# Spare matrix turns during the key maximum, a weight loaded last and split between squares, and a softmax normalised in a later product

### Which function is being tuned?

```python
def sm(a, b):
    s = scale * (a @ b.transpose(0, 2, 1))
    s = s - s.max(-1, keepdims=True)
    e = np.exp(s)
    return e / (e.sum(-1, keepdims=True) + 1e-09)
a2k = sm(agents, k)
agent_v = a2k @ v
q2a = sm(q, agents)
x = q2a @ agent_v

h = x @ w_in                                   # first layer
g = np.where(h >= 1, h, np.where(h <= -1, 0.0, (h + 1) ** 2 / 4))
y = g @ w_out

h2 = y @ w_in2                                 # second layer
r = np.maximum(h2, 0.0)
out = (s * (r * r) + b) @ w_out2
```

### What was edited?

Ten turns of the identity (products whose result nobody reads) are put on PE between the last key scores and the turn of the late maximum. The load of the second output weight moves from behind the eighth value block to the end of the queue, and its split on POOL is cut into 16 pieces of 128 columns, one behind each of the squares 6 to 21. The key softmax is no longer normalised in the fold of the two groups: the fold uses only the factor and constants, the sums are turned into a column by one product with `ones`, and the reciprocal is multiplied in where M is rounded and split. In this, the spreads of the two sums over all rows fall away, and the second chunk's maximum and the sums on DVE change their order. The core of the diff (declarations and counts of the constants left out):

```diff
@@ -424,14 +428,13 @@
                 sp.dma_start(kv_ring[:, n], v[:, n * KV_COLS:(n + 1) * KV_COLS]).then_inc(v_loaded[n], 16)
                 if n == 5:
                     load_q(1, 1)
-                if n == 7:
-                    sp.wait_ge(w_out1_split, 1)
-                    sp.dma_start(w_stage[0][:], w_out2).then_inc(w_out2_loaded, 16)
             sp.dma_start(v_last_sb[:], v_last).then_inc(v_loaded[KV_BLOCKS], 16)
 
             split = m_parts[KEPT - 1].stop
             sp.dma_start(w_in1_sb[:, 0:split], w_in1[:, 0:split]).then_inc(w_in1_first_loaded, 16)
             sp.dma_start(w_in1_sb[:, split:D_FF], w_in1[:, split:D_FF]).then_inc(w_in1_loaded, 16)
+            sp.wait_ge(w_out1_split, 1)
+            sp.dma_start(w_stage[0][:], w_out2).then_inc(w_out2_loaded, 16)
             for slot in range(IO_RING):
                 sp.sem_inc(out_slot_free[slot], 16)
 
@@ -507,9 +510,10 @@
                 pe.matmul(top_banks[n][:, 0:n_agents], a_tops[:, n:n + 1].to_broadcast([n_agents, 128]), ident[0:n_agents, 0:n_agents],
                           start=True, stop=True).then_inc(a_max_spread, 1)
 
-            def spread_sum(n):
-                pe.wait_ge(a_sum_ready, n + 1)
-                pe.matmul(sum_spread(n), ones[:], a_sum[:, n], start=True, stop=True).then_inc(a_sum_spread, 1)
+            def turn_total():
+
+                pe.wait_ge(a_total_ready, 1)
+                pe.matmul(total_turned(), a_total[:, 0:ROWS], ones[:, 0:2], start=True, stop=True).then_inc(a_total_turned, 1)
 
             def weigh_v(n):
                 rows = block_rows(n)
@@ -525,7 +529,8 @@
 
             def fold_values(n):
 
-                pe.wait_ge(a_fold_ready, n + 1)
+                pe.wait_ge(a_fold_ready, 1)
+                pe.wait_ge(halves_ready, 2)
                 pe.wait_ge(a_values_kept[n], 2)
                 mm = pe.matmul(h1_ps[0][:, 0:ROWS], a_values[0:ROWS, n], a_fold[0:ROWS, n, 0:ROWS], start=(n == 0), stop=(n == 1))
                 if n == 1:
@@ -540,6 +545,7 @@
                     turn_max(0)
                 if g + 1 == groups_until(EARLY + 2):
                     spread_max(0)
+            keep_awake(10)
             turn_max(1)
 
             for n in range(BLOCKS):
@@ -549,16 +555,14 @@
                     pe.wait_ge(a_top_ready, 2)
                     score_q(0, 0, 0)
                 if n == EARLY + 2:
-                    pe.wait_ge(consts_ready, 9)
+                    pe.wait_ge(consts_ready, 10)
                     turn_probs(0)
                 if n == KV_BLOCKS - 2:
-                    spread_sum(0)
                     score_q(1, 1, 0)
-                if n == KV_BLOCKS - 1:
-                    spread_sum(1)
                 weigh_v(n)
             for n in range(2):
                 fold_values(n)
+            turn_total()
             turn_probs(1)
 
             pe.wait_ge(agent_v_t_ready, 1)
@@ -634,7 +638,7 @@
                         if f == 0:
                             pe.wait_ge(y_split, i)
                         if isinstance(i, int) and n == 0:
-                            pe.wait_ge(w2_split, 1)
+                            pe.wait_ge(w_in2_split, 1)
 
                         at_least(pe, relu2_ready, n - H2_BANKS + 1)
                         if isinstance(n, int) and n < H2_BANKS:
@@ -666,7 +670,7 @@
 
                             at_least(pe, out_ready, i - 1)
                         if isinstance(i, int) and n == 0:
-                            pe.wait_ge(w2_split, 2)
+                            pe.wait_ge(w_out2_split, TILES)
                             pe.wait_ge(bias_ready, 1)
                         pe.wait_ge(g2_split, n + 1)
                         slot = place % SPLIT_RING
@@ -695,7 +699,7 @@
                 act.wait_ge(a_shifted, n + 1)
                 nc.scalar.activation(block_scores(n), block_scores(n), ACT.Exp, scale=SCALE).then_inc(a_exp_ready, 1)
 
-            act.wait_ge(consts_ready, 9)
+            act.wait_ge(consts_ready, 10)
             for n in range(BLOCKS):
                 for g in range(groups_until(n - 1) if n else 0, groups_until(n)):
                     keep_scores(g)
@@ -730,7 +734,8 @@
 
             def round_m(n):
                 act.wait_ge(m_ready, n + 1)
-                nc.scalar.copy(m_hi[:, m_parts[n]], m_out(n)).then_inc(m_hi_ready, 1)
+                act.wait_ge(a_recip_ready, 1)
+                nc.scalar.activation(m_hi[:, m_parts[n]], m_out(n), ACT.Copy, scale=a_recip[:]).then_inc(m_hi_ready, 1)
 
             for n in range(KEPT):
                 round_m(n)
@@ -873,8 +878,11 @@
                 dve.wait_ge(a_block_sum, EARLY if n == 0 else BLOCKS)
                 nc.vector.tensor_reduce(a_sum[:, n], subs(sum_by_tile(n), n_agents).rearrange("p t a -> p a t"), AX.X, ALU.add).then_inc(a_sum_ready, 1)
 
-            dve.wait_ge(consts_ready, 9)
+            dve.wait_ge(consts_ready, 10)
             nc.vector.tensor_tensor(halves[:], ident[0:ROWS, 0:n_agents], ident[0:ROWS, LOW:ROWS], ALU.add).then_inc(halves_ready, 1)
+            dve.wait_ge(halves_ready, 1)
+            nc.vector.tensor_copy(subs(a_fold[:, 1], LOW)[:, :, 0:n_agents],
+                                  halves[:].rearrange("p (t a) -> p t a", t=1).to_broadcast([ROWS, 2, n_agents])).then_inc(halves_ready, 1)
             for n in range(EARLY):
                 max_block(n)
             merge_max(0)
@@ -908,43 +916,44 @@
                     invert_q(0)
                     scale_q(0)
             merge_sum(0)
-            for n in range(EARLY, BLOCKS):
+            dve.wait_ge(a_factor_ready, 1)
+            nc.vector.tensor_tensor(subs(a_fold[:, 0], LOW)[:, :, 0:n_agents],
+                                    halves[:].rearrange("p (t a) -> p t a", t=1).to_broadcast([ROWS, 2, n_agents]),
+                                    a_factor[0:ROWS].rearrange("p (t a) -> p t a", t=1).to_broadcast([ROWS, 2, n_agents]),
+                                    ALU.mult).then_inc(a_fold_ready, 1)
+            dve.wait_ge(a_sum_ready, 1)
+            nc.vector.tensor_tensor(a_scaled[:], a_sum[:, 0], a_factor[:], ALU.mult).then_inc(a_scaled_ready, 1)
+            for n in range(EARLY, BLOCKS - 1):
                 sum_block(n)
-            merge_sum(1)
             max_q(1)
             shift_q(1)
-
-
-            dve.wait_ge(a_factor_ready, 1)
-            dve.wait_ge(a_sum_spread, 1)
-            nc.vector.tensor_tensor(a_scaled[:], sum_spread(0), a_factor[:], ALU.mult).then_inc(a_scaled_ready, 1)
+            sum_block(BLOCKS - 1)
+            merge_sum(1)
             dve.wait_ge(a_scaled_ready, 1)
-            dve.wait_ge(a_sum_spread, 2)
-            nc.vector.scalar_tensor_tensor(a_denom[:], sum_spread(1), SUM_GUARD, a_scaled[:], ALU.add, ALU.add).then_inc(a_denom_ready, 1)
-            dve.wait_ge(a_denom_ready, 1)
-            nc.vector.reciprocal(a_recip[:], a_denom[:]).then_inc(a_recip_ready, 1)
-            dve.wait_ge(a_recip_ready, 1)
-            nc.vector.tensor_tensor(a_weight[:], a_factor[:], a_recip[:], ALU.mult).then_inc(a_weight_ready, 1)
-            dve.wait_ge(a_weight_ready, 1)
-            dve.wait_ge(halves_ready, 1)
-            for n, weight in enumerate((a_weight, a_recip)):
-                nc.vector.tensor_tensor(subs(a_fold[:, n], LOW)[:, :, 0:n_agents],
-                                        halves[:].rearrange("p (t a) -> p t a", t=1).to_broadcast([ROWS, 2, n_agents]),
-                                        weight[0:ROWS].rearrange("p (t a) -> p t a", t=1).to_broadcast([ROWS, 2, n_agents]),
-                                        ALU.mult).then_inc(a_fold_ready, 1)
-            sum_q(1)
-            invert_q(1)
-            scale_q(1)
+            dve.wait_ge(a_sum_ready, 2)
+            nc.vector.tensor_tensor(subs(a_total[:], LOW)[:, :, 0:n_agents],
+                                    a_sum[:, 1:2].to_broadcast([128, 2, n_agents]),
+                                    a_scaled[:].rearrange("p (t a) -> p t a", t=1).to_broadcast([128, 2, n_agents]),
+                                    ALU.add).then_inc(a_total_ready, 1)
 
 
             dve.wait_ge(v_used, BLOCKS)
             nc.vector.tensor_copy(a_values[half_rows(0), 1], value_banks[1][half_rows(0), 0:C]).then_inc(a_values_kept[1], 1)
             dve.wait_ge(agent_v_summed, 1)
             nc.vector.tensor_copy(agent_v_t[:], h1_ps[0][:, 0:ROWS]).then_inc(agent_v_t_ready, 1)
+            dve.wait_ge(a_total_turned, 1)
+            nc.vector.tensor_scalar(a_denom[:], total_turned()[:, 0:1], SUM_GUARD, 0.0, ALU.add, ALU.add).then_inc(a_denom_ready, 1)
+            dve.wait_ge(a_denom_ready, 1)
+            nc.vector.reciprocal(a_recip[:], a_denom[:]).then_inc(a_recip_ready, 1)
+            dve.wait_ge(a_recip_ready, 1)
+            sum_q(1)
+            invert_q(1)
+            scale_q(1)
 
             def split_m(n):
                 dve.wait_ge(m_hi_ready, n + 1)
```

(38 more changed lines are left out.)

### What did one profiled run look like?

How to read it: one execution, slowest core, us unless ns; L and a number is a source line. 1 busy time by engine, 2 the same in 40 slices (tenths; PEclk the granted TensorE clock), 3 DMA queues, 4 the chain that set the end, 5 groups by cost and what they waited for, 6 DMA issues and landing times.

```text
span 1097.1 us, 16823 instructions
## 1 busy us (share of the span) xinstructions
PE 1081.7 (99%) x5353; PEld 901.3 (82%) x5353; DVE 910.9 (83%) x1461; ACT 926.3 (84%) x1748; POOL 839.1 (76%) x1222
## 2 busy tenths in 40 slices
PE   8899999999999999999999999999999999999998
PEld 7767888888888888888888888888888888888886
DVE  4688888888888888888888888888888888888876
ACT  3387888888888888888888888888889889888887
POOL 1677888888888888888888888888888888888850
PEclk9899999999999999999999999999999999999999
DMA  9700000000000000000000000000000000000000
GB/s 360 300 1 1 1 20 19 1 20 20 1 20 19 1 20 20 1 20 19 1 20 20 1 19 20 1 20 20 1 19 20 1 20 19 1 19 10 1 10 18
DMA packets 12152, 30.86 MB, mean 28 GB/s; under 512 B 1600, under 2 KB 8224, under 8 KB 11680
## 3 DMA queue, kind: packets, MB, share of 16 engines
q1 hardware_dynamic: 12064, 29.80, 7.7%
HBM read 23.40 MB, written 6.39 MB: 27 GB/s over the span
## 4 chain that ended last, share of the span: by engine, by line
PE 96%; DVE 2%; ACT 1%; DMA 1%; issue 0%; POOL 0%; SPq 0%; ACTq 0%; DVEq 0%; POOLq 0%
PE ps_y L606 8%; PE ps_h L645 8%; PE ps_h L647 8%; PE ps_o L674 8%; PE ps_o L676 8%; PE ps_h L646 8%; PE ps_o L675 8%; PE ps_h L624 8%; PE ps_y L608 8%; PE ps_h L625 8%; PE ps_y L607 8%; PE ps_job L468 2%; PE ps_h L493 1%; PE ps_job L476 1%; PE ps_y L521 1%; DMA sb_kv_ring<-in_k 1%
## 5 line engine op out<-in xcount | busy, mean ns | idle before, releaser
L1104 POOL TENSOR_TENSOR sb_g_lo<-sb_square,sb_g_hi 128x500 fp32r<-128x500 f32 x376 | 479.9, 1276 | 31.3
L972 DVE SCALAR_TENSOR_TENSOR ps_h<-sb_square,ps_h 128x500 f32<-128x500 f32 (+1 forms) x400 | 271.9, 680 | 117.4 <-ACT sb_square L746 115.6
L754 ACT ACTIVATE sb_g_hi<-ps_h 128x500 fp32r<-128x500 f32 (+1 forms) x400 | 235.7, 590 | 99.9 <-DVE ps_h L972 99.7
L957 DVE SCALAR_TENSOR_TENSOR sb_g_lo<-ps_h,sb_g_hi 128x500 fp32r<-128x500 f32 (+1 forms) x400 | 270.8, 677 | 23.9 <-ACT sb_g_hi L754 13.7
L962 DVE TENSOR_SCALAR sb_below<-ps_h 128x500 f32<-128x500 f32 (+1 forms) x376 | 254.0, 676 | 10.0 <-PE ps_h L625 9.4
L775 ACT ACTIVATE sb_relu<-ps_h 128x500 f32<-128x500 f32 (+1 forms) x400 | 235.6, 589 | 23.2 <-PE ps_h L647 9.8
L784 ACT ACTIVATE sb_square<-sb_relu 128x500 f32<-128x500 f32 (+1 forms) x400 | 245.9, 615 | 0.8
L746 ACT ACTIVATE sb_square<-sb_below 128x500 f32<-128x500 f32 (+1 forms) x376 | 231.5, 616 | 0.0
L1102 POOL TENSOR_SCALAR sb_g_hi<-sb_square 128x500 fp32r<-128x500 f32 x376 | 226.9, 604 | 0.0
L1101 POOL TENSOR_TENSOR sb_gate<-sb_ones 1x1 f32<-1x1 f32 x376 | 69.7, 185 | 147.7 <-ACT sb_square L784 147.7
L606 PE MATMUL ps_y<-sb_g_hi,sb_w_out_hi 128*128 128x500 f32 (+1 forms) x400 | 160.3, 401 | 1.7 <-DVE sb_g_lo L957 1.4
(11 more groups left out here) (111 smaller groups left out, 1253.7 us busy)
## 6 DMA issues: line engine op xcount, KB each, us to landing
sb_q_ring<-in_q SPq DMA_DIRECT2D x25, 250.0 KB, 2.9
sb_kv_ring<-in_v SPq DMA_DIRECT2D x12, 512.0 KB, 13.9
out<-sb_out_ring SPq DMA_DIRECT2D x24, 250.0 KB, 2.1
sb_kv_ring<-in_k SPq DMA_DIRECT2D x11, 512.0 KB, 10.0
sb_w_stage<-in_moe_w_out SPq DMA_DIRECT2D x2, 1024.0 KB, 12.0
sb_w_stage<-in_moe_w_in SPq DMA_DIRECT2D x1, 1024.0 KB, 17.0
sb_w_in<-in_moe_w_in SPq DMA_DIRECT2D x1, 768.0 KB, 13.9
sb_kv_ring<-in_k SPq DMA_DIRECT2D x2, 256.0 KB, 3.3
```

Source lines behind the costliest of these rows:

```text
L957: nc.vector.scalar_tensor_tensor(g1_lo[:, slot, 0:columns], h1_bank(n, place), 0.0, as_f32(g1_hi[:, slot, 0:columns]), ALU.max, ALU.subtra ...
L972: nc.vector.scalar_tensor_tensor(h, square1[:, place % WORK_RING, 0:width(n)], 1.0, h, ALU.min, ALU.add).then_inc(g1_summed, 1)
L1104: nc.gpsimd.tensor_tensor(g2_lo[:, place % SPLIT_RING, 0:columns], square, as_f32(hi), ALU.subtract).then_inc(g2_split, 1)
```

### How long did it take before?

| what | value |
|---|---|
| time, median of 3 runs | 1097.97 us (1097.64 to 1099.42) |
| span of the profiled execution | 1097.1 us |
| PE busy | 1081.7 us (99%) |
| DVE, ACT, POOL busy | 83%, 84%, 76% |
| share of PE in the chain that ended last | 96% |
| first product with M starts | 53.39 us from the span's start |

### What was predicted before the run?

The main loop was taken as PE-bound and untouched, so only the end of the first 24 steps counted: -2.5 us in the opening plus 2.9 us on POOL gave +0.4 us, 1098.4 us, no change; range 1094.0 to 1102.0 us.

### What happened to the run time?

About level: a run takes 0.43% more time than it did.

| | before | changed |
|---|---|---|
| time, median of 4 runs each | 1098.45 us (1097.64 to 1099.42) | 1104.02 us (1103.44 to 1104.63) |
| ratio | | 1.0043, 95% interval 1.003 to 1.0055 |
| span of the profiled execution | 1097.1 us | 1102.0 us |

What follows compares the result with a forecast made beforehand.

Steps and rivals of the forecast that it cites:

- an opening 2.5 us shorter: Before the first product with M: spread of the maximum about 1.3 us earlier, another 1.2 us from DVE, 41 to 49 us.
- squares 2.9 us longer: On POOL, second square to second square: ten squares with pieces make 16.4 us instead of about 13.5 us.
- this mechanism: On POOL: pieces of the split come on top of the squares, and the chunk's y waits for them, some 2.9 us.
- the first product with M would start 2.5 us earlier: End of the opening on PE: earlier spread, dropped sum spreads and earlier values bring the first product 2.5 us forward.
- The rival named for the slower side: PE idles over 2 us before M, first steps run at half clock: some 4 us more, 1102 us; slower had 0.30.
- with the turns I expect full clock, and DVE binds from there: At the late maximum: full PE clock, spread about 1.3 us earlier, then DVE's shifts and sums bind, not PE.
- the 1.3 us: At the late maximum: how much earlier its spread on PE would come with the turns of the identity, an estimate.

### Why was the prediction wrong?

The forecast was no change, +0.4 us with 1102 us as the upper end; measured was a ratio of 1.0043, 1104.02 us beside 1098.45 us. It was a sum of two terms, an opening 2.5 us shorter and squares 2.9 us longer. Both were off, in the same direction. In the traces, up to the second layer's first work, the change costs 5.0 us: -0.44 us at the first product with M, +1.85 us for a half clock behind it, +4.44 us for the pieces between the seventh and the seventeenth square, and 0.88 us given back from there to the last of the 24 squares. From there on nothing changes, 1003.8 us before and 1003.7 us with the change. Of the 4.6 us that the sum missed, 3.9 us lie in the opening and its clock, 0.7 us in the pieces.

**The main cause of the slowdown is the split of the second output weight in 16 pieces behind the first squares, 3.6 us after what is given back.** With the load of that weight in one and the same place, the whole split gave 1102.88 us and the pieces 1107.43 us: 4.55 us by the medians, 3.6 us by the ratios to the kernel before (1.0039 and 1.0072). The traces show where: from the seventh to the seventeenth square, 17.9 us with pieces and 13.5 us before. The prediction named this mechanism; the size of its term failed. It took 0.40 us a piece by columns, and 0.15 us, which no row gave, for the start of two instructions. The trace shows 0.30 and 0.47 us, 0.77 us together. At 2048 columns the same two instructions took 1.90 and 4.53 us, so a column costs 0.8 and 2.1 ns (the difference of the durations over 1920 columns), and about 0.2 us of each instruction does not shrink with the columns. Sixteen pieces are 12.3 us of POOL where the whole was 6.4 us, and none of the whole was on the path. Squares that had started every 1.35 us on average now start every 1.79 us, POOL's own time, and y of the chunk waits for them.

The Trainium skill bears this out in part. Its page GPSIMD Engine Reference, section 3.1, gives 4497 ns for a two-input operation on 2048 columns; the trace agrees, 4.53 us. Section 2.1 tells of a dispatch in software for each instruction, at tens of cycles; no run here shows what the 0.2 us that stay are made of.

**The step "the first product with M would start 2.5 us earlier" failed, and it is the larger part of the miss.** Its front half held: the last value product ended 1.9 us earlier and the folded values were ready 3.0 us earlier. The prediction stopped there and did not follow PE's program order. M stands on PE behind the turn of the second chunk's probabilities. The change puts the sum that starts this chunk's chain behind the reciprocal of the key sums on DVE, so it started only 0.6 us earlier, at 48.78 us, and M waited until 51.37 us for something that it doesn't read. From the end of the last value product to the first product with M it is 4.2 us before and 5.7 us with the change, and the first product gained 0.44 us. With the three instructions of that chain moved ahead of the copy of the last values, and nothing else, that stretch was 4.8 us and the kernel took 1100.22 us, ratio 1.0009: 3.8 us less. In the traces, which lie 3.5 us apart, 0.9 us of this is the stretch and 1.0 us the half clock behind it. The other 1.6 us lie ahead of the end of the last value product, where the two kernels are the same: there the changed kernel's execution ran at 0.53 of the clock from 39 to 42 us, and this one at 1.00.

Nor do the pieces and the load alone explain the change. The load at the end of the queue is worth 3.2 us (1107.43 us with it put back, 1104.2 us without), and with both load and split as before the remaining parts still cost 3.4 us by the medians (1102.88 us beside 1099.46 us), 4.3 us by the ratio.

**The rival named for the slower side did happen, as an addition.** It was that PE, done with the values early, idles before M and runs the first steps at half clock, for some 4 us. PE was idle for 2.65 us ahead of M, and the clock fell to half, 0.50 from 54 to 58 us: the first product took 0.76 us in place of 0.47 us, and from it to the seventh square it was 10.4 us and not 8.6 us. With 20 turns of the identity in that idle time the clock was 1.00 from 39 us on, that stretch took 8.7 us and the kernel 1101.77 us, 2.4 us less. So the 4 us are 1.8 us in this trace; in the three runs whose clock stayed low longest, 0.50 from 54 to 58 us and 0.50 to 0.76 up to 62 us, the stretch took 11.0 to 11.3 us. The Trainium skill, page TensorE: Matmul & The Clock Gate, section What's actually happening, has it that activity releases the throttle, which the windows with the 20 turns agree with.

**The step "with the turns I expect full clock, and DVE binds from there" failed in its second half.** What reads the spread of the maximum did start 1.78 us earlier, where 1.3 us were forecast. But PE then reached the values sooner and waited for them, 1.65 us at 38.13 us in the changed kernel's execution, and the clock fell there (0.53 from 39 to 42 us). Nor was the clock sure to be full before that: from 30 to 34 us it was 1.00 in this execution, 0.73 and 0.66 in the runs with the 20 turns and with the moved chain, which are the same kernel up to there. Without the ten turns the kernel took 1104.14 us, beside 1104.2 us with them; the interval, 1102.3 to 1105.6 us, is too wide to say whether they gave the 1.3 us.

What stays open: how much of the 3.8 us of the moved chain, and of the 2.4 us of the 20 turns, belongs to the 1.6 us by which the executions differ ahead of both edits; and whether the moved chain and the whole split add up, since no run joins them.

### What carries over to other kernels?

Work that is off the critical path in one piece can bind when it is cut up and put between the instructions of a balanced pipeline: add its fixed cost for each piece, and compare the engine's own time for a step with the step's spacing. When a result comes earlier, follow the program order of the engine that reads it: what stands before it in that queue decides, whether the result needs it or not. A gain in clock at one place can be lost again at the next idle stretch that it opens. And when two traces are compared, measure from the last point that the edit cannot have touched: here two executions of the same instructions lay 1.6 us apart before it.

### What did the runs show of the hardware that was not expected?

The place of a buffer in SBUF changed the rate of its transfers. With the ring of keys and values at byte 132512 of a partition, six traces move 407 to 408 GB/s from 15 to 33 us; at byte 132608 three move 414 to 416 GB/s, two of the kernel before and one of the changed kernel with 96 unused bytes per partition put ahead. The second place is a multiple of 256 bytes, the first is not. The Trainium skill, page DMA: Bandwidth & Descriptors, section How a descriptor splits into AXI transactions, says that a read that doesn't start at a multiple of 256 bytes costs extra beats; the runs agree in direction, for a destination, which the section doesn't speak of.

The clock also fell without a long idle stretch: with the second chunk's chain moved ahead, PE's longest wait from 45 us on was 1.24 us, among short products, and the turn at 48.10 us already took 0.80 us in place of 0.61 us.
